# Attention probabilities of 14 units turned by DVE blocks and two DMAs

### What is the reference?

```python
scores = scale * np.matmul(q, k.transpose(0, 1, 3, 2))
scores = np.where(masks[None], scores, -1e9)
scores = scores - np.max(scores, axis=-1, keepdims=True)
attn = np.exp(scores)
attn = attn / (np.sum(attn, axis=-1, keepdims=True) + 1e-09)
x = np.matmul(attn, v)          # then heads side by side: (4, 576, 512)
theta = x @ w_theta
yr = np.einsum('ts,bsd->btd', w_tok_r, x * np.cos(theta))
yi = np.einsum('ts,bsd->btd', w_tok_i, x * np.sin(theta))
u = x + yr + yi
x = u + np.maximum(u @ w_ch, 0.0)
...  # a second block: x @ w_in, a mix over tokens, @ w_out
```

### What was edited?

For units 10 to 23 TensorE's six transposes and ScalarE's copy out of PSUM go. DVE transposes the probabilities in blocks of 32x32 into `pblocks`; a DMA of ScalarE's queue writes `pblocks` to a scratch in DRAM; three DMAs of SyncE's queue read it back so that keys stand on the partitions of `probsT`. `pblocks` is a single buffer, the scratch and `probsT` have two slots. The values of these units follow five steps behind the scores instead of four, and the values of a batch's last unit move behind a mix block (`drain(at + 6)`). The value matmuls take their 64 columns as two groups of 32.

```diff
-TURN_LAG, LAG = 3, 4
+TURN_LAG, LAG, FAR_LAG = 3, 4, 5
+KB, QB = TK // 32, P // 32
+BLOCK = NJ * 32
...
-            return flow("turn", i - TURN_LAG + 1) + flow("norm", i) + flow("value", i - LAG + 1)
+            return flow("turn", i - TURN_LAG + 1) + flow("norm", i) + flow("value", i - (LAG if i < EARLY + LAG else FAR_LAG) + 1)
...
-                order += step(at + 5) + xs_of + [("mix", b, 5), ("tile", n, 0), ("tile", n, 1), ("rotate", n, 0), ("mix", b, 6)]
+                order += step(at + 5) + xs_of + [("mix", b, 5)] + drain(at + 6) + [("tile", n, 0), ("tile", n, 1), ("rotate", n, 0), ("mix", b, 6)]
...
-                order += step(at + 4) + step(at + 5) + xs_of + [("mix", b, 3), ("tile", n, 0), ("tile", n, 1), ("rotate", n, 0), ("mix", b, 4)]
+                order += step(at + 4) + step(at + 5) + xs_of + [("mix", b, 3)] + drain(at + 6) + [("tile", n, 0), ("tile", n, 1), ("rotate", n, 0), ("mix", b, 4)]
...
+        def by_dma(t):
+
+            return t - EARLY if t >= EARLY else None
...
+            def fetch_probs(t):
+                n, slot = by_dma(t), t % 2
+                sp.wait_ge(blocks_out[slot], 16 * (n // 2 + 1))
+                sp.wait_ge(values_mixed, t - 1)
+                turned = probsT[:, slot].rearrange("k j q -> k (j q)").rearrange("k (g f) -> k g f", g=QB)
+                for k in range(KB):
+                    sp.dma_start(turned[k * 32:(k + 1) * 32], blocks_d[slot, :, k * BLOCK:(k + 1) * BLOCK]
+                                 .rearrange("(g a) f -> a g f", g=QB)).then_inc(probsT_in[slot], 16)
...
+            def send_blocks(t):
+                n, slot = by_dma(t), t % 2
+                act.wait_ge(blocks_ready, n + 1)
+                if n >= 2:
+                    act.wait_ge(probsT_in[slot], 16 * KB * (n // 2))
+                nc.scalar.dma_start(blocks_d[slot], pblocks[:, :, :].rearrange("p k f -> p (k f)")).then_inc(blocks_out[slot], 16)
...
+            def turn_blocks(t):
+
+                n = by_dma(t)
+                dve.wait_ge(probs_ready, t + 1)
+                if n:
+                    dve.wait_ge(blocks_out[(t - 1) % 2], 16 * ((n - 1) // 2 + 1))
+                nc.vector.transpose(pblocks[:, :, :].rearrange("p k (j q) -> p j k q", j=NJ),
+                                    probs[:, t % RP].rearrange("q j (k a) -> q j k a", k=KB)).then_inc(blocks_ready, 1)
...
-                pe.wait_ge(probsT_ready, t + 1)
+                n, turned = by_dma(t), probsT[:, t % 2]
+                if n is None:
+                    pe.wait_ge(probsT_ready, t + 1)
+                else:
+                    pe.wait_ge(probsT_in[t % 2], 16 * KB * (n // 2 + 1))
+                    turned = turned.rearrange("k j q -> k (j q)").rearrange("k (g j q) -> k j g q", g=QB, j=NJ)
...
+                                heads, out = turned[:, e * UT + k, 2 * c:2 * c + 2, :], out.rearrange("d (g q) -> d g q", g=2)
...
-                if what == "turn":
+                if what == "turn" and by_dma(key[0]) is None:
                     turn(key[0])
```

More of the change, by code:

```diff
@@ L131, in build @@
              ("near", [P, P + NEAR * TK], bf16), ("mask", [P, (len(MASKS) - NEAR) * TK], bf16),
-             ("probs", [P, RP, NJ, TK], f32), ("probsT", [TK, 2, NJ, P], f32),
+             ("probs", [P, RP, NJ, TK], f32), ("pblocks", [P, KB, BLOCK], f32), ("probsT", [TK, 2, NJ, P], f32),
              ("rowmax", [P, 2, NJ], f32), ("den", [P, 2, NJ], f32), ("rden", [P, 2, NJ], f32)],
@@ L150, in build @@
         stage, bias = m["stage"], m["bias"]
-        qk, vv, near, mask, probs, probsT = (m[n] for n in ("qk", "vv", "near", "mask", "probs", "probsT"))
+        qk, vv, near, mask, probs, pblocks, probsT = (m[n] for n in ("qk", "vv", "near", "mask", "probs", "pblocks", "probsT"))
+        blocks_d = nc.dram_tensor("blocks_dram", (2, P, KB * BLOCK), f32).ap()
         rowmax, den, rden = (m[n] for n in ("rowmax", "den", "rden"))
@@ L187, in build @@
                              "probs_ready", "probs_turned", "probsT_ready"))
+        blocks_ready = sem("blocks_ready")
+        blocks_out, probsT_in = ([sem(f"{name}{i}") for i in range(2)] for name in ("blocks_out", "probsT_in"))
         values_mixed, xT_ready = sem("values_mixed"), sem("xT_ready")
@@ L417, in load_bias @@
                 sp.dma_start(bias[:, :], w_d[:, at:at + width]).then_inc(bias_in, 16)
+            def fetch_probs(t):
[6 more added lines that the diff above has]
+                                 .rearrange("(g a) f -> a g f", g=QB)).then_inc(probsT_in[slot], 16)
             for what, *key in order:
+                if what == "turn" and by_dma(key[0]) is not None:
+                    fetch_probs(key[0])
                 if what == "load_mask":
@@ L634, in _ @@
             for what, *key in order:
-                if what == "turn":
+                if what == "turn" and by_dma(key[0]) is None:
                     probs_over(key[0])
+                if what == "turn" and by_dma(key[0]) is not None:
+                    send_blocks(key[0])
                 if what == "exp":
@@ L678, in center @@
                 dve.wait_ge(max_ready, i + 1)
-                if i >= RP:
+                if RP <= i < EARLY + RP:
                     dve.wait_ge(probs_turned, i - RP + 1)
+                if i >= EARLY + RP:
+                    dve.wait_ge(blocks_ready, by_dma(i - RP) + 1)
                 nc.vector.tensor_tensor(probs[:, i % RP].rearrange("q (e t) k -> q e t k", e=2), scores,
                                         highest[:, :, :, None].to_broadcast([P, 2, UT, TK]), ALU.subtract).then_inc(centered_ready, 1)
+            def turn_blocks(t):
[5 more added lines that the diff above has]
+                                    probs[:, t % RP].rearrange("q j (k a) -> q j k a", k=KB)).then_inc(blocks_ready, 1)
             def sums(t):
@@ L822, in _ @@
                     center(key[0])
+                if what == "turn" and by_dma(key[0]) is not None:
+                    turn_blocks(key[0])
                 if what == "norm":
@@ L907, in value @@
                         for e in range(2):
-                            last = nc.tensor.matmul(psum[e * D:(e + 1) * D, VALUES, c * UQ + k * TQ:c * UQ + (k + 1) * TQ],
-                                                    values[:, k, 2 * c + e, :], probsT[:, t % 2, e * UT + k, c * TQ:(c + 1) * TQ],
-                                                    start=True, stop=True)
+                            out = psum[e * D:(e + 1) * D, VALUES, c * UQ + k * TQ:c * UQ + (k + 1) * TQ]
+                            if n is None:
+                                heads = turned[:, e * UT + k, c * TQ:(c + 1) * TQ]
+                            else:
+                                heads, out = turned[:, e * UT + k, 2 * c:2 * c + 2, :], out.rearrange("d (g q) -> d g q", g=2)
+                            last = nc.tensor.matmul(out, values[:, k, 2 * c + e, :], heads, start=True, stop=True)
                 last.then_inc(values_mixed, 1)
```

### Where does the old version spend its time?

One profiled execution on the slowest core, in us unless ns is written; L12 is line 12 of the kernel. 1 busy time (PEld: TensorE's weight loads), 2 busy tenths in 40 slices (PEclk: granted clock), 3 DMA queues, 4 the chain that ended last, 5 costly groups with the idle time before them and its releaser, 6 DMA issues.

```text
span 525.7 us, 10133 instructions
## 1 busy us (share of the span) xinstructions
PE 507.4 (97%) x4279; PEld 460.0 (88%) x4281; DVE 271.1 (52%) x507; ACT 228.4 (43%) x401; POOL 97.6 (19%) x67
## 2 busy tenths in 40 slices
PE   7879899999999999999999999999999999999996
PEld 3668789889989989889999899898998989989995
DVE  5988368565755515576226726156261462806260
ACT  3788625567544745473016552314223036224221
POOL 1677813028200550304005000000000000000000
PEclk9999999999999999999999999999999999999999
DMA  8995334004400100202004000200002000020002
GB/s 271 323 272 146 117 123 143 1 19 150 134 2 1 46 24 1 80 2 81 1 1 153 24 1 0 81 2 0 1 1 99 2 2 0 1 82 0 1 8 93
DMA packets 14285, 32.73 MB, mean 62 GB/s; under 512 B 1696, under 2 KB 2080, under 8 KB 14240
## 3 DMA queue, kind: packets, MB, share of 16 engines
q1 hardware_dynamic: 13952, 31.79, 19.7%
q10 hardware_dynamic: 288, 0.30, 0.2%
HBM read 27.36 MB, written 4.72 MB: 61 GB/s over the span
## 4 chain that ended last, share of the span: by engine, by line
PE 89%; DVE 4%; DMA 2%; POOL 2%; ACT 1%; issue 1%; DVEq 0%
PE psum L916 27%; PE psum L918 26%; PE psum L917 26%; PE psum L908 2%; PE psum L895 2%; PE psum L882 2%; DMA vv<-v_dram 2%; PE psum L1002 2%; PE psum L946 1%; DVE probs L681 1%; DVE rowmax L677 1%; PE psum L875 1%; DMA near<-near_dram 1%; POOL z_lo L456 1%; POOL probs L445 1%
## 5 line engine op out<-in xcount | busy, mean ns | idle before, releaser
L916 PE MATMUL psum<-w_tok_hi,z_hi 128*128 128x288 f32 x288 | 87.3, 303 | 2.3 <-POOL z_lo L456 1.1
L917 PE MATMUL psum<-w_tok_lo,z_hi 128*128 128x288 f32 x288 | 84.8, 294 | 0.0
L918 PE MATMUL psum<-w_tok_hi,z_lo 128*128 128x288 f32 x288 | 84.8, 294 | 0.0
L916 PEld LDWEIGHTS psum<-w_tok_hi,z_hi 128*128 128x128 f32 x288 | 54.0, 188 | 3.9 <-issue 1.4
L917 PEld LDWEIGHTS psum<-w_tok_lo,z_hi 128*128 128x128 f32 x288 | 54.1, 188 | 0.0
L918 PEld LDWEIGHTS psum<-w_tok_hi,z_lo 128*128 128x128 f32 x288 | 54.0, 188 | 0.0
L456 POOL TENSOR_TENSOR z_lo<-trig,z_hi 128x1152 fp32r<-128x1152 f32 (+2 forms) x13 | 32.2, 2478 | 60.0 <-ACT z_hi L534 59.9
L743 DVE TENSOR_TENSOR xT<-psum,xT 128x288 f32<-128x288 f32 x32 | 14.5, 456 | 53.5 <-PE psum L918 53.5
L916 PE MATMUL psum<-u_hi,w_ch_hi 128*128 128x288 f32 x128 | 37.8, 295 | 1.2 <-DVE u_lo L754 1.2
L916 PE MATMUL psum<-w_sp_hi,vn_hi 128*128 128x288 f32 x128 | 38.5, 301 | 0.0
L917 PE MATMUL psum<-w_sp_lo,vn_hi 128*128 128x288 f32 x128 | 37.7, 295 | 0.0
(11 more groups left out here) (147 smaller groups left out, 1220.9 us busy)
## 6 DMA issues: line engine op xcount, KB each, us to landing
qk<-qk_dram SPq DMA_DIRECT2D x24, 416.0 KB, 4.8
vv<-v_dram SPq DMA_DIRECT2D x24, 288.0 KB, 4.3
stage<-w_dram SPq DMA_DIRECT2D x20, 256.0 KB, 3.0
out_dram<-result SPq DMA_DIRECT2D x16, 256.0 KB, 2.0
stage<-w_dram SPq DMA_DIRECT2D x14, 288.0 KB, 6.3
out_dram<-result SPq DMA_DIRECT2D x4, 128.0 KB, 2.3
bias<-w_dram SPq DMA_DIRECT2D x1, 288.0 KB, 2.7
near<-near_dram ACTq DMA_DIRECT2D x1, 224.0 KB, 4.1
```

The source lines that it names most:

```text
L916: nc.tensor.matmul(out, sh, mh, start=(first and i == 0), stop=False)
L917: nc.tensor.matmul(out, sh, ml, start=False, stop=False)
L918: last = nc.tensor.matmul(out, sl, mh, start=False, stop=(final and i == len(steps) - 1))
```

### What were the times without the change?

| | |
|---|---|
| time, median of 3 runs | 527.36 us (527.27 to 529.49) |
| span of the profiled execution | 525.7 us |
| TensorE (PE) busy | 507.4 us, 97% |
| DVE, ACT, POOL busy | 271.1, 228.4, 97.6 us |
| granted TensorE clock | 9 tenths or more in every slice of the page |
| waits of TensorE from 84 to 200 us | three, of 0.7, 0.6 and 0.6 us |
| first and last TensorE transposes of probabilities | 11.6 and 193.8 us |
| one `mix` block (27 matmuls), 140.0 us on | 3.6 us |

### What was expected?

TensorE was taken as the bound from about 80 to 197 us of the span. From 527.4 us, 3.2 us gained and 1.7 us of waiting added gave 525.9 us, range 521.5 to 531.5.

### What happened to the run time?

New time over old: 1.0104, so slower.

| | before | after |
|---|---|---|
| time, median of 4 runs | 527.5 us (527.27 to 529.49) | 533.05 us (530.91 to 537.71) |
| ratio after / before | | 1.0104, 95% interval 1.0053 to 1.0155 |
| span of the profiled execution, mean granted clock | 525.7 us, 0.999 | 530.1 us, 0.995 |
| PE busy | 507.4 us (97%) | 500.9 us (94%) |
| first scores of unit 10 to first transposes of x of the last batch | 66.05 to 206.23: 140.2 us | 65.98 to 209.57: 143.6 us |

The kernel became slower by about 1%. The last row is the stretch in which the change acts; it grew by 3.4 us, and the rest of the 4.4 us between the two spans lies behind it. The four runs after had mean granted clocks of 0.995, 0.981, 0.990 and 0.995, and took 531.9, 537.7, 534.2 and 530.9 us: the lower the clock, the longer the run.

A forecast was written before the change was run, and what follows sets the result against it.

The forecast's parts named there:

- the trip through DRAM: Units 10 to 23: store 2.0 us, load 3.6 us, with residual add and block transpose about 7 us; TensorE waits 1.7 us.
- What leaves TensorE: Transposes of 14 units, 0.75 us each, at most 10.5 us; most expected back as idle time, gain about 3.2 us.
- five pairs of neighbouring steps: Units 12/13, 14/15, 16/17, 20/21, 22/23: second scores wait for first's centering; about no gain, 14/15 loses 0.6 us.
- DVE's block transpose: On DVE ahead of the centering: estimated at 0.76 us, the time of the equally large subtraction.
- the forecast's 1.7 us: Unit 22: one mix block and two value blocks, about 5.3 us, cover a 7 us trip; TensorE waits near 1.7 us.
- The way to a slower kernel: Round trip 10 us, fetches queued behind loads; units 11, 16, 17, 22 wait 2 to 4 us; 533 us; slower 0.32.

### Why was the prediction wrong?

The forecast was 525.9 us in a range of 521.5 to 531.5; the kernel took 533.05 us. The step that failed is the price of the trip through DRAM: the store in it was put at 2.0 us and took 4.2 and 4.5 us beside the kernel's own loads at two units (11 and 17) for which no wait was forecast. A second term, the clock after a wait, was not in the sum at all.

- **What leaves TensorE.** Six transposes at 0.75 us a unit, 10.5 us for 14 units, were taken as the most that could go, and only 3.2 us as what would: in five pairs of neighbouring steps TensorE would wait for DVE's centering instead. This was right, the mechanism and the size. The waits of scores for centering rose from 0.9 to 8.1 us. With the store and the fetch left out and all else as changed, the stretch of the change took 136.9 us against 140.2 us before, 3.3 us less, and the kernel 0.9953 of its time.
- **DVE's block transpose** was estimated at 0.76 us and measured 0.77 us. The Trainium skill, "Vector Engine (DVE) Microarchitecture Reference", section 3.8, has the transposing front-end sustain one element per cycle and lane; the trace agrees as far as it goes, since the transpose took as long as a subtraction of the same 128x576 elements.
- **The trip through DRAM: the main cause.** Some 7 us was estimated, of a store of 2.0 us and a load of 3.6 us that stood in the profile before, with a wait of 1.7 us at unit 22 alone. The trips measured 9.4, 9.3 and 7.1 us, and TensorE waited 1.72, 1.51 and 2.03 us at units 11, 17 and 22: 5.3 us. The part after the store was sized about right: 4.5, 4.0 and 3.7 us from the fetch's issue to the values. The store's 2.0 us had been read from the later part of the kernel, 331.8 us on, where no loads run. In the stretch of the change it took 3.4 to 3.8 us in the median, beside loads of 416 and 288 KB. With those loads left out it took 2.1 us, the waits at units 11 and 17 vanished, and the time fell from 1.0125 to 0.9991 of the kernel before. At unit 22 the wait came near the forecast's 1.7 us partly by luck: some 1.2 us of it would have been waited in any case for ScalarE's copy of the values before, which stood behind the issue of the next store and which the forecast didn't count.
- **The clock** wasn't in the sum at all. After the wait of 2.03 us, which ended at 196.99, TensorE ran at 0.50 of its clock, 1.2 GHz, until about 200.4, and a block of 4.6 us took 6.1 us. A second profile of the same kernel shows 3.50 us of waiting with half clock behind it, and its median clock was 0.990, where the kernel before had 0.997. With unused matmuls put into the waits the clock stayed at 1.00 through a longer one, of 3.2 us. The Trainium skill, "TensorE: Matmul & The Clock Gate", section "HAM oscillation — how this bites in real kernels", describes matmuls that wait for DMA and go on at the lower clock; the trace agrees (0.50 from 198 to 200 us).
- **The sum for the profiled execution:** 10.5 us removed, 7.2 us more of waiting for centering, 5.3 us for probabilities, 0.4 us for the split of x, 1.5 us lost to the clock, and 1.3 us of waits of before that have gone: 2.6 us longer, of the 3.4 us measured in the stretch. The other 0.8 us is not attributed. From the kernel with the store and the fetch left out it comes out much the same: its 136.9 us, 5.3 us of waits for probabilities less 0.7 us that it waits at unit 22 too, and 1.5 us of clock are 143.0 us, and 143.6 us were measured. What the forecast hadn't counted is above all 3.2 us at units 11 and 17 and 1.5 us of clock. The median grew by 5.5 us, more than the profiled span, since some of its runs had lower clocks (537.7 us at 0.981).
- **The way to a slower kernel** that the forecast named, a trip of 10 us with waits of 2 to 4 us at units 11, 16, 17 and 22, 533 us in all, was nearly what happened: three units of the four, shorter waits, and the clock for the rest. In the second profile all four waited, 1.30, 0.99, 0.77 and 3.50 us. But its reason, fetches that queue behind other loads, isn't what the traces show: the stores were late, and the fetches were issued as they landed. That its 533 us was hit is in part luck, since it left the clock out.

What stays open: the gain of all 10.5 us was not reached even with the store and the fetch left out and the scores in two pairs of PSUM banks, which took away both kinds of wait (0.992 of the time before, about 4 us). DVE then held the next batch up by 3.3 us, with half clock behind it; how much of that is due to the block transposes wasn't measured. Nor is it known by what the loads slow the store.

### What carries over to other kernels?

Price a DMA by a row from the stretch in which it will run, and with the traffic that the change itself adds; a store at the quiet end of this kernel landed in little more than half the time. Work taken off a busy engine gains only where that engine isn't about to wait: look for the wait that the removed work was covering, here the centering of the unit before. And a wait on a dense TensorE can cost more than its length, because the clock may fall behind it.

### What did the runs show of the hardware?

- A wait of 2.03 us was followed by half clock, waits of 1.72 and 1.51 us in the same execution were not.
- Mean granted clock and time go together from run to run: the kernel before took 527.7 us at 1.000 and 532.9 us at 0.990, the change 530.9 us at 0.995 and 537.7 us at 0.981.
- A store of 288 KB from 128 partitions landed in 2.1 us (median) with the kernel's loads left out and in 3.8 us among loads of 416 and 288 KB.
